# Last keys' column maximum on TensorE, a second key buffer, earlier half loads of weights, and another order of work in layer one

**Profile.** The page is one execution under the profiler, slowest core; times in us unless marked ns, Lnnn a source line. Parts: engine busy times, 40 slices in busy tenths (PEclk is TensorE's granted clock), DMA queues, the critical chain, the costliest instruction groups (busy, mean ns, idle before and its releaser), DMA issues.

```text
span 856.4 us, 11363 instructions
## 1 busy us (share of the span) xinstructions
PE 821.4 (96%) x4382; PEld 711.6 (83%) x4382; DVE 522.2 (61%) x761; ACT 480.9 (56%) x826; POOL 156.7 (18%) x191
## 2 busy tenths in 40 slices
PE   7999999999878898999999999999999999999998
PEld 5788887888767787788788898989899989998897
DVE  6887777747755557777887465453554653634433
ACT  6655334344455566676767656664655655645543
POOL 5000000010211122413241212112112121121110
PEclk9999999999989999999999999999999999999999
DMA  9922511210223222213122213112322121331212
GB/s 258 335 60 62 113 41 41 65 53 15 72 60 83 63 64 72 76 53 95 55 94 75 74 49 99 50 58 90 124 75 74 50 92 57 123 99 49 71 54 74
DMA packets 110166, 69.96 MB, mean 82 GB/s; under 512 B 47136, under 2 KB 96288, under 8 KB 110112
## 3 DMA queue, kind: packets, MB, share of 16 engines
q1 hardware_dynamic: 109152, 68.11, 27.2%
q10 hardware_dynamic: 960, 1.11, 0.5%
HBM read 64.49 MB, written 4.72 MB: 81 GB/s over the span
## 4 chain that ended last, share of the span: by engine, by line
PE 75%; DVE 5%; DMA 5%; POOL 5%; ACT 4%; issue 4%; SPq 2%; POOLq 0%; DVEq 0%; ACTq 0%
PE banks L1334 26%; PE banks L1374 24%; PE banks L1280 9%; PE banks L1298 9%; DMA W_raw<-in_moe_w_in_dram 4%; PE banks L1378 4%; PE banks L1263 1%; PE banks L1231 1%; ACT X_hi L696 1%; POOL W_raw L602 1%; POOL W_raw L600 1%; POOL W_raw L599 1%; POOL W_raw L604 1%; DMA q_raw<-in_q_dram 1%; PE banks L1244 1%
## 5 line engine op out<-in xcount | busy, mean ns | idle before, releaser
L1374 PE MATMUL banks<-O_hi,G 128*128 128x512 f32 x640 | 221.2, 393 | 2.1 <-ACT xy L822 1.2
L1334 PE MATMUL banks<-X_hi,W_hi 128*128 128x384 f32 (+1 forms) x560 | 186.4, 333 | 11.1 <-ACT cbuf L782 7.6
L1334 PE MATMUL banks<-X_hi,W 128*128 128x384 f32 (+1 forms) x560 | 183.6, 328 | 0.0
L1374 PEld LDWEIGHTS banks<-O_hi,G 128*128 128x128 f32 x640 | 120.1, 188 | 24.6 <-issue 2.7
L1119 DVE TENSOR_TENSOR hbuf<-banks,cbuf 128x384 f32<-128x384 f32 (+1 forms) x40 | 21.2, 529 | 177.9 <-PE banks L1334 177.9
L1334 PEld LDWEIGHTS banks<-X_hi,W_hi 128*128 128x128 f32 x560 | 106.6, 190 | 24.5 <-ACT cbuf L782 9.2
L1374 PE MATMUL banks<-O,G 128*128 128x512 f32 x320 | 126.1, 394 | 0.0
L599 POOL TENSOR_TENSOR W_raw<-W_raw 128x256 f32<-128x256 f32 x40 | 33.2, 830 | 462.9 <-DMA W_raw<-in_moe_w_in_dram 455.9
L1140 DVE TENSOR_TENSOR G<-hbuf,G 128x384 fp32r<-128x384 f32 (+1 forms) x160 | 84.2, 539 | 54.6 <-ACT G L814 54.4
L1334 PEld LDWEIGHTS banks<-X_hi,W 128*128 128x128 f32 x560 | 106.7, 191 | 0.0
L1334 PE MATMUL banks<-T,W_hi 128*128 128x384 f32 (+1 forms) x320 | 104.9, 328 | 0.0
(11 more groups left out here) (118 smaller groups left out, 1319.1 us busy)
## 6 DMA issues: line engine op xcount, KB each, us to landing
O_raw<-in_moe_w_out_dram SPq DMA_DIRECT2D x40, 512.0 KB, 3.6
W_raw<-in_moe_w_in_dram SPq DMA_DIRECT2D x40, 256.0 KB, 2.7
W_raw<-in_moe_w_in_dram SPq DMA_DIRECT2D x80, 128.0 KB, 2.8
out_dram<-xy SPq DMA_DIRECT2D x18, 256.0 KB, 2.6
kbuf<-in_k_dram SPq DMA_DIRECT2D x24, 144.0 KB, 3.1
g_flat<-in_v_dram SPq DMA_DIRECT2D x24, 144.0 KB, 3.3
win_raw<-in_moe_w_in_dram SPq DMA_DIRECT2D x3, 1024.0 KB, 11.5
wout_raw<-in_moe_w_out_dram SPq DMA_DIRECT2D x3, 1024.0 KB, 13.0
```

The source lines that it names most:

```text
L1334: last = nc.tensor.matmul(bank_a(n) if on_a else bank_b(n), w[:, i, :], x[:, i, :], start=(name in ("P1", "P5", "P2") and i == 0 and m == ...
L1374: last = nc.tensor.matmul(Z[i], g2[:, f, a, cols], w[:, f, :], start=(j == 0 and f == 0 and m == 0), stop=(j == NJ - 1 and f == 1 and m == ...
```

**Old kernel.**

| | before |
|---|---|
| time, median of 3 runs | 859.41 us (858.06 to 863.68) |
| profiled execution, its own time | 858.26 us |
| its span | 856.4 us |
| TensorE busy | 821.4 us, 96% |
| VectorE busy | 522.2 us, 61% |
| ScalarE busy | 480.9 us, 56% |
| GpSimd busy | 156.7 us, 18% |

**Computes.**

```python
def _attn_ref(q, k, v):
    q_s = np.exp(q - np.max(q, axis=-1, keepdims=True))
    q_s = q_s / (np.sum(q_s, axis=-1, keepdims=True) + 1e-09)
    k_s = np.exp(k - np.max(k, axis=2, keepdims=True))          # over the sequence, per column
    k_s = k_s / (np.sum(k_s, axis=2, keepdims=True) + 1e-09)
    return q_s @ (k_s.transpose(0, 1, 3, 2) @ v)

# q, k, v: (4, 8, 576, 64) -> x: (2304, 512); w_in (512, 2048), w_out (2048, 512), all float32
x = attention output, heads side by side
layer one: h = x @ w_in1;  x = (s * relu(h)**2 + b) @ w_out1
layer two: h = x @ w_in2;  out = (h * tanh(softplus(h))) @ w_out2
```

**Patch.** For the late keys (`pos == 4`) TensorE transposes the 96 x 128 column maxima, VectorE reduces the transposed tile along its free axis into one column of `ktop`, and TensorE multiplies that column, broadcast, with the identity, which gives the maximum in every row; `k_shift` reads it from PSUM. Odd and even late units have a key buffer each, and a unit's keys are loaded, shifted and exponentiated a step sooner. The weights of a step come as four quarters, two of them (A11, A21) ahead of the others and on a semaphore of their own; GpSimd starts with S3. `W_lower` is two instructions. In layer one's steps ScalarE and VectorE have another order of work, and the next block's operands are made at other steps (`LATE_X`). The x product of unit (5, 0) moves from step 5 to step 4, and in the last chunks the late units' work and the operands' low parts stand elsewhere (not shown). Layer two's steps keep their order.

```diff
-                self.k = xy[0:SP, p, TILE:TILE + PAIR * J * D] if first else kbuf[0:SP, :]
+                self.late = pos == 4
+                self.second = self.late and p % 2 == 0
+                self.k = (xy[0:SP, p, TILE:TILE + PAIR * J * D] if first else
+                          kbuf2[0:SP, :] if self.second else kbuf[0:SP, :])
+                self.kmax = kcol1 if self.late and p % 2 else kmax1
+
+                self.ktop_bank = Hb[3] if p < 2 else Hb[1]
+                self.kmaxT = self.ktop_bank[:, p % 2 * SP:(p % 2 + 1) * SP]
+                self.kspread = self.ktop_bank[0:SP, TILE // 2 + p % 2 * P:TILE // 2 + (p % 2 + 1) * P]
                 start = TILE + PAIR * J * D
...
 
-        X_ORDER = ("B11", "T1", "T2", "B22", "T3", "B21", "T4")
+        X_USUAL = ("B11", "T1", "T2", "B22", "T3", "B21", "T4")
+        X_LATE = ("B11", "T1", "B21", "T3", "T2", "B22", "T4")
...
-        LATE_X = ({5: ("T1", "T3", "T2", "T4")},
-                  {6: ("B11", "T1", "T2", "B22"), 7: ("T3", "B21", "T4")},
-                  {6: ("B11", "T1", "T2"), 7: ("B22", "T3", "B21", "T4")})
+        LATE_X = ({4: ("T1", "T3"), 5: ("T2", "T4")},
+                  {4: ("B11",), 5: ("T1", "B21"), 6: ("T3", "T2"), 7: ("B22", "T4")},
+                  {4: ("B11",), 5: ("T1",), 6: ("B21", "T3", "T2"), 7: ("B22", "T4")})
+
...
             def load_k(n):
-                if not n.fresh:
+                if n.late and n.p == 0:
+                    sp.wait_ge(g_used, FC - 1 + 6)
+                elif n.late:
+                    sp.wait_ge(kv_done, n.ki - 1)
+                elif not n.fresh:
                     sp.wait_ge(kv_done, n.ki)
                 for h in range(PAIR):
-                    sp.dma_start(n.kh[:, h], k_u[n.ki, :, h]).then_inc(k_in, 16)
+                    sp.dma_start(n.kh[:, h], k_u[n.ki, :, h]).then_inc(k2_in if n.second else k_in, 16)
...
+                f, half = 2 * (n % NJ) + (name in ("A21", "A22")), name in ("A12", "A22")
+                sp.dma_start(W_raw[n % 2][:, W_UNIT[name]],
+                             w_in_d[layer(n)][:, 2 * half:2 * half + 2, f * P:(f + 1) * P]).then_inc(landed[n % 2], 16)
+
+            def load_W_top(n):
                 if n == 0:
                     sp.wait_ge(g_used, FC - 1 + GF)
                 elif n == 1:
                     sp.wait_ge(h_ready, FIRST)
-                elif n == 2:
+                else:
+                    sp.wait_ge(bank_a_done, 4 * (n - 2) + 3)
+                load_W_block(n, "A11", W_top_in)
+                load_W_block(n, "A21", W_top_in)
+
+            def load_W(n):
+                if n == 2:
                     sp.wait_ge(bank_b_done, 3)
-                else:
+                elif n > 2:
                     sp.wait_ge(bank_a_done, 4 * (n - 1))
-                f, raw, w = 2 * (n % NJ), W_raw[n % 2], w_in_d[layer(n)]
-                sp.dma_start(raw[:, 1:3].rearrange("p u k c -> p (u k) c"),
-                             w[:, :, f * P:(f + 1) * P]).then_inc(W_in[n % 2], 16)
-                for u, rows in ((0, slice(0, 2)), (3, slice(2, 4))):
-                    sp.dma_start(raw[:, u], w[:, rows, (f + 1) * P:(f + 2) * P]).then_inc(W_in[n % 2], 16)
+                load_W_block(n, "A22", W_in)
+                load_W_block(n, "A12", W_in)
 
             def load_O(n):
...
             def sums(n):
                 unit = lambda name: W_raw[n % 2][:, W_UNIT[name]]
-                pool.wait_ge(W_in[n % 2], 48 * (n // 2 + 1))
+                pool.wait_ge(W_top_in[n % 2], 32 * (n // 2 + 1))
+                nc.gpsimd.tensor_tensor(unit("S3"), unit("A11"), unit("A21"), ALU.subtract).then_inc(S_done, 1)
+                pool.wait_ge(W_in[n % 2], 32 * (n // 2 + 1))
                 nc.gpsimd.tensor_tensor(unit("S1"), unit("A21"), unit("A22"), ALU.add).then_inc(S_done, 1)
-                nc.gpsimd.tensor_tensor(unit("S3"), unit("A11"), unit("A21"), ALU.subtract).then_inc(S_done, 1)
-                pool.wait_ge(S_done, 4 * n + 1)
+                pool.wait_ge(S_done, 4 * n + 2)
                 nc.gpsimd.tensor_tensor(unit("S2"), unit("S1"), unit("A11"), ALU.subtract).then_inc(S_done, 1)
...
                     column_max(Unit(pos, p))
-            sums(0)
-            column_max(late_unit(0))
-            for n in range(NSTEP - 1):
-                sums(n + 1)
-                if n and late_unit(n):
-                    column_max(late_unit(n))
+            for n in range(NSTEP):
+                sums(n)
...
                     take_z(0, 4)
 
-            for n in range(NSTEP):
+            def step_of_layer_one(n):
                 k, j = divmod(n, NJ)
                 leave = n > 0 and j == 0
-                turning = leave and BLOCKS[k - 1][0] == 0
                 take_p(n, "P1")
-                if n and layer(n - 1) == 0:
+                if n:
+                    finish_layer_one(n - 1)
+                take_p(n, "P5")
+                if late_unit(n - 1):
+                    take_x(late_unit(n - 1))
+                take_p(n, "P6")
+                if leave:
+                    stage_turn(k - 1)
+                W_high(n + 1, 0)
+                O_high(n)
+                if n == NP:
+                    take_x(Unit(5, 0))
+                affine(n, "C12")
+                G_high(n, "C12")
+                W_high(n + 1, 1)
+                take_p(n, "P7")
+                if leave:
+                    take_z(k - 1, 2)
+                if n < 3:
+                    k_exp(late_unit(n + 1))
+                for name in x_at(n, 1):
+                    X_high(k + 1, name)
+                if n == 2 * NJ - 2:
+                    act.preload_act_table_set("mish")
+                affine(n, "C22")
+                G_high(n, "C22")
+                relu21(n)
+                if leave:
+                    take_z(k - 1, 0)
+                affine(n, "C11")
+                G_high(n, "C11")
+                if n == 0:
+                    take_y(TILES - 1)
+
...
-                dve.wait_ge(k_in, 16 * PAIR * (n.ki - NP + 1))
-                if not n.fresh:
-                    dve.wait_ge(kcol_done, n.ki - NP)
-                nc.vector.tensor_reduce(kmax1[0:SP, :].rearrange("s (h d) -> s h d", h=PAIR),
+                if n.second:
+                    dve.wait_ge(k2_in, 16 * PAIR * (n.p // 2 + 1))
+                else:
+                    dve.wait_ge(k_in, 16 * PAIR * (2 * NP + n.p // 2 + 1 if n.late else n.ki - NP + 1))
+                if n.late and n.p > 1:
+                    dve.wait_ge(kmaxT_done, n.p - 1)
+                elif not n.fresh:
+                    dve.wait_ge(kcol_done, 2 * NP if n.late else n.ki - NP)
+                nc.vector.tensor_reduce(n.kmax[0:SP, :].rearrange("s (h d) -> s h d", h=PAIR),
                                         n.kh.rearrange("s h j d -> s h d j"), AX, ALU.max).then_inc(kmax_done, 1)
...
+                dve.wait_ge(kmaxT_done, n.p + 1)
+                nc.vector.tensor_reduce(ktop[:, n.p:n.p + 1], n.kmaxT, AX, ALU.max).then_inc(ktop_done, 1)
 
...
 
             def k_shift(n):
-                dve.wait_ge(kcol_done, n.ki - NP + 1)
-                kc = kcol1[0:SP, :].rearrange("s (h d) -> s h d", h=PAIR).unsqueeze(2).to_broadcast([SP, PAIR, J, D])
+                if n.late:
+                    dve.wait_ge(kspread_done, max(n.p + 1, 2))
+                else:
+                    dve.wait_ge(kcol_done, n.ki - NP + 1)
+                kc = (n.kspread if n.late else kcol1[0:SP, :]).rearrange("s (h d) -> s h d", h=PAIR).unsqueeze(2).to_broadcast([SP, PAIR, J, D])
...
 
-            def W_lower(n):
-                dve.wait_ge(W_hi_done, 2 * n + 2)
-                nc.vector.tensor_tensor(W_lo[n % 2][:, 1:8], W_raw[n % 2][:, 1:8], W_hi[n % 2][:].bitcast(F32),
+            def W_lower(n, part):
+                units = slice(1, 4) if part == 0 else slice(4, 8)
+                dve.wait_ge(W_hi_done, 2 * n + part + 1)
+                dve.wait_ge(S_done, 4 * n + 4)
+                nc.vector.tensor_tensor(W_lo[n % 2][:, units], W_raw[n % 2][:, units],
+                                        W_hi[n % 2][:, units.start - 1:units.stop - 1].bitcast(F32),
...
                     X_lower(n // NJ + 1, name)
 
-            for n in range(NSTEP):
+            def step_of_layer_one(n):
                 k, j = divmod(n, NJ)
                 leave = n > 0 and j == 0
-                first = layer(n) == 0
-                if n and layer(n - 1) == 0:
+                tops = late_unit(n + 1) if n > 0 else None
+                if n:
                     G_lower(n - 1, "C21")
                     next_operands(n - 1)
-                if n and late_unit(n):
-                    k_max(late_unit(n))
+                if tops:
+                    k_max(tops)
+                W_lower(n + 1, 0)
+                if tops:
+                    k_top(tops)
                 sum12(n)
-                if first:
-                    square_of(n, "C12")
-                if n and late_unit(n):
```

(152 more changed lines are left out.)

35 lines of the change are left out of this document (18 added, 17 removed).

**Outcome.** Run time went down by 2.8%.

The changed kernel takes 835.19 us (median of 4 runs, 834.83 to 836.11) against 858.73 us beside it (4 runs, 857.90 to 863.68). The ratio is 0.9717, with a 95% interval of 0.9689 to 0.9744: 23.5 us, or 2.8%, faster. In the profile the span falls from 856.4 to 833.2 us and TensorE's busy time from 821.4 to 816.8 us, so that its idle time falls from 35.0 to 16.4 us.

A forecast was written before the change was run, and what follows sets the result against it. TensorE was taken to bound the kernel, busy 821.4 of 856.4 us. 859.4 - 15 (late keys) - 5 (layer one) = about 839 us; predicted 840, range 832 to 851, with 0.88 for faster by over 1%.

The forecast's parts named there:

- The late keys: Before the product of keys and values: 12.2 us of waits plus 5.8 of lower clock, less some 3, gives 15 us back.
- What held GpSimd up: Ahead of the late keys' exponential: GpSimd's column maximum, 5.88 us standing unexplained plus 0.72 us of reduction, delays TensorE.
- Layer one: Waits of the seven products for ScalarE, 7.6 + 3.3 us: 5 us of the 10.9 recovered.
- Earlier weights take one of four GpSimd sums out of the chain: In layer one: a reason given for recovering 5 of the 10.9 us that the seven products wait for ScalarE.
- the operand copies of the next block no longer stand ahead of the gates: Layer one's new order: the other reason given for recovering 5 of the seven products' 10.9 us of waits.
- The way to slower: Layer one's sixteen steps: VectorE waits for late weights' sums before the second output quarter; 1.5 us a step, 24 in all: 863 us.

**Why the prediction was right.**

It forecast 840 us within 832 to 851 and faster by over 1%; the time was 835.19 us. The main cause of the gain is that the late keys' column maximum left GpSimd: with that reduction left out, and nothing else changed, the kernel before went from 863.43 to 842.34 us. The new way keeps 14.1 us of that, and the weights' new loads and sums bring most of the rest.

- **The late keys, 15 us forecast.** The forecast took 12.2 us of waits for the keys' exponential and 5.8 us of lower clock, less 3 us for added instructions and new waits. With the keys' new way and without the new loads, sums and order in layer one, the time was 846.81 us beside 860.93, so 14.1 us. (That kernel still has the weight subtraction in two instructions and the new places of work in the last chunks, which were not run apart.) The net was right partly by luck, since two errors offset each other: leaving the reduction out gave 21.1 us and not 18, and what the new way gives back is about 7 us (21.1 - 14.1) and not 3. The place of most of it was right, the last chunks: TensorE waits there 4.17 us for VectorE's short reduction, which stands behind other work, and runs part of what follows at the lower clock. The added TensorE instructions are eight calls of about 0.25 to 0.5 us, some 3 us together. With that wait taken out the kernel took 829.89 us, 5.3 us less; with the old order of layer one in both, on one chip, 828.80 us against 835.19, 6.4 us less.
- **What held GpSimd up.** The forecast read "a span that no profile entry explains" of 5.88 us and 0.72 us of reduction as the price of the call. The reduction made twice took 863.06 us beside 862.43, with the second 0.11 us behind the first: the 5.88 us belong to the change from sums to the reduction. The change back takes time too, and it costs where the weights are there first: with the reduction a step sooner, GpSimd's next sums began 2.8 and 3.9 us after their weights had landed, and the kernel took 847.82 us, where the reduction's removal gave 842.34.
- **Layer one, 5 us forecast of 10.9 us of waits.** This is the term that was mis-sized. From the keys' new way alone (846.81 us) to the whole change, run beside it (835.74 us), it is 11.1 us, and 0.2 us of the waits is left. Of that, quarter loads with the first sum made from the first two gave 8.1 us (838.70 us, on another chip), at the old moment of loading. Loading those two sooner gave some 3 us more with the old order (835.19 us); the intervals of the two ratios just overlap, so this is not clear of the noise. With the new order it gave 8 us (843.85 to 835.74 us, across chips).
- **The reason given for it was half wrong.** "Earlier weights take one of four GpSimd sums out of the chain" names what counted, together with the smaller loads, which the forecast did not name. That "the operand copies of the next block no longer stand ahead of the gates", the new order, counted for nothing that these runs resolve: with the order undone the kernel took 835.19 us, as with it. Whether the order would have helped with the loads of before was not run.
- **The way to slower** was that VectorE waits for the next weights' sums before it forms the second output quarter. It exists, and the earlier weights cover it. With the weights loaded at the old moment, the new order took 843.85 us and the old one 838.70 us. That is 5.2 us, where the prediction feared 24. Of TensorE's longer waits, 2.0 us were for the output quarters and 2.9 us for the short reduction of the late keys, which stands behind the same weight subtraction and which the prediction did not name.

The steps add up, partly across chips: 14.1 + 8.1 + 3.5 + 0 = 25.7 us, against 25.2 us (860.93 - 835.74) beside each other and 23.5 us in the first comparison. The whole was 3.5 to 5 us more than the 20 forecast, nearly all of it in layer one.

Two things stay open. The 8.1 us were not split by a run between smaller loads and the sooner first sum: smaller loads alone gave 3.4 us in the kernel before, whose late keys still stalled. And nothing here shows what GpSimd does in its idle time at a change, beyond two short MODIFY_POOL_CONFIG records at the start of it.

**What to carry to other kernels.**

A GpSimd operation of another kind among elementwise work costs more than its row: look at the idle time ahead of it and at the delay of the work behind it, and either group such calls or give them to an engine that needs no change. Count of the idle time only what is left after the operation's data have landed. A transfer that feeds a chain of sums is best cut where the first sum can start, before any queue is reordered. Here reordering was worth nothing once the data came in time, and cost 5 us when they did not; and when work moves to the busiest engine, check what its new instruction has to wait for.

**What the runs showed of the hardware that had not been expected.**

- A change of GpSimd from elementwise sums to the reduction over partitions showed 5.74 to 6.10 us of idle time ahead of the reduction, each time that it waited for no other engine. Back at the sums, where no load ended the wait, the first came 6.7 to 8.6 us behind the reduction, of which, in the kernel with the reduction a step sooner, 2.79 and 3.90 us lay after the weights had landed. A second reduction in a row came after 0.11 us.
- A wait of TensorE of 4.41 us was followed by a granted clock of 0.76 in a stretch of 10 us, and one of 4.17 us by 0.83, with 0.50, that is 1.2 instead of 2.4 GHz, in the 2 us from 208 to 210 us. Where that wait was taken away, the stretch of 10 us had 1.00, and the time fell by 5.3 us (between groups, new order) and by 6.4 us (on one chip, old order) for a wait of 4.17. The Trainium skill (TensorE: Matmul & The Clock Gate, Part 1) names the same two levels; the trace agrees, with 1.00 and 0.50.
- One GpSimd sum of 128 x 256 elements took from 0.73 to 2.17 us in the kernel before, so the four sums of a step are no fixed cost.
